# Attention and two MLPs on one core: TensorE takes the attention steps in pairs

**Profile.** How to read it: one execution, slowest core, us unless ns; L and a number is a source line. 1 busy time by engine, 2 the same in 40 slices (tenths; PEclk the granted TensorE clock), 3 DMA queues, 4 the chain that set the end, 5 groups by cost and what they waited for, 6 DMA issues and landing times.

```text
span 486.6 us, 8155 instructions
## 1 busy us (share of the span) xinstructions
PE 479.9 (99%) x3120; PEld 409.4 (84%) x3120; DVE 250.1 (51%) x659; ACT 149.6 (31%) x393; POOL 183.3 (38%) x260
## 2 busy tenths in 40 slices
PE   8999999999999999999999999999999999999997
PEld 7788878888988989989888888888888888888885
DVE  7778766687756757562434443334333443334330
ACT  5999974333251342431111111121111113111111
POOL 5688997999830050021999950000000000000000
PEclk9999999999999999999999999999999999999999
DMA  6988661400000006331000000020000002000002
GB/s 185 275 230 221 177 186 45 168 7 1 1 1 0 1 0 227 120 115 59 1 0 2 0 0 1 0 88 0 2 0 0 1 0 88 0 1 0 0 1 86
DMA packets 17208, 27.88 MB, mean 57 GB/s; under 512 B 1488, under 2 KB 8208, under 8 KB 17168
## 3 DMA queue, kind: packets, MB, share of 16 engines
q1 hardware_dynamic: 16352, 26.95, 18.4%
q10 hardware_dynamic: 816, 0.39, 0.3%
HBM read 24.20 MB, written 3.15 MB: 56 GB/s over the span
## 4 chain that ended last, share of the span: by engine, by line
PE 96%; ACT 2%; DVE 1%; POOL 1%; issue 0%; DVEq 0%; POOLq 0%; ACTq 0%
PE bank L695 27%; PE bank L712 27%; PE bank L587 14%; PE bank L614 14%; PE bank L545 5%; PE bank L528 5%; PE bank L511 3%; PE bank L599 2%; ACT pr L744 1%; ACT den L753 0%; ACT ostg L920 0%; DVE tab L1043 0%; DVE tab L1041 0%; DVE sb L1064 0%; DVE tab L1038 0%
## 5 line engine op out<-in xcount | busy, mean ns | idle before, releaser
L1227 DVE TENSOR_SCALAR gw<-bank,acol 128x512 f32<-128x512 f32 x48 | 36.0, 750 | 143.1 <-PE bank L695 142.7
L915 ACT ACTIVATE gh<-gw 128x512 fp32r<-128x512 f32 x48 | 30.2, 632 | 209.9 <-PE bank L712 206.9
L695 PE MATMUL bank<-xh,w1h 128*128 128x512 f32 x192 | 75.0, 391 | 0.0
L695 PE MATMUL bank<-xl,w1h 128*128 128x512 f32 x192 | 74.7, 389 | 0.0
L695 PE MATMUL bank<-xh,w1l 128*128 128x512 f32 x192 | 74.7, 389 | 0.0
L712 PE MATMUL bank<-w2h,gh 128*128 128x512 f32 x192 | 74.7, 389 | 0.0
L712 PE MATMUL bank<-w2l,gh 128*128 128x512 f32 x192 | 74.7, 389 | 0.0
L712 PE MATMUL bank<-w2h,gl 128*128 128x512 f32 x192 | 74.7, 389 | 0.0
L744 ACT ACTIVATE pr<-sb,nmx 128x168 f32<-128x168 f32 x96 | 40.5, 423 | 8.3 <-DVE nmx L1064 7.4
L614 PE MATMUL bank<-lnh,woh 128*128 128x384 f32 x128 | 42.9, 335 | 0.0
L614 PE MATMUL bank<-lnh,wol 128*128 128x384 f32 x128 | 42.8, 335 | 0.0
(11 more groups left out here) (100 smaller groups left out, 781.7 us busy)
## 6 DMA issues: line engine op xcount, KB each, us to landing
w_raw<-in_moe_w_in SPq DMA_DIRECT2D x4, 1024.0 KB, 6.9
w_raw<-in_moe_w_out SPq DMA_DIRECT2D x4, 1024.0 KB, 9.9
vw<-in_v SPq DMA_DIRECT2D x8, 384.0 KB
out<-ostg SPq DMA_DIRECT2D x12, 256.0 KB, 3.2
qT<-in_q SPq DMA_DIRECT2D x7, 384.0 KB, 4.9
kT<-in_k SPq DMA_DIRECT2D x7, 384.0 KB, 6.5
wi_raw<-in_moe_w_in SPq DMA_DIRECT2D x4, 512.0 KB, 7.7
wo_raw<-in_moe_w_out SPq DMA_DIRECT2D x4, 512.0 KB, 4.6
```

Of the source, the lines that this page charges most:

```text
L695: last = nc.tensor.matmul(gps[n % 4], w[:, q, kk, P * c:P * (c + 1)], x, start=(kk == 0 and w is w1h and x is hi), stop=(kk == KD - 1 and ...
L915: nc.scalar.activation(gh[n % GRING][:, :], gw[:, n % 2, :], ACT.Copy).then_inc(gh_ready, 1)
L1227: nc.vector.tensor_scalar(dst, src, 0.0, acol[:, f:f + 1], ALU.min, ALU.mult).then_inc(gneg_done, 1)
```

**Starting point.**

| | before |
|---|---|
| device time, median of 3 runs | 488.33 us (488.32 to 488.42) |
| span of the profiled execution | 486.6 us |
| PE busy | 479.9 us (99%) |
| DVE, ACT, POOL busy | 250.1, 149.6, 183.3 us |
| the chain that ended last | PE 96%, ACT 2%, DVE 1%, POOL 1% |
| lines of the attention on TensorE in that chain | L545 5%, L528 5%, L511 3% |

**Computes.**

```python
# q, k, v: (2, 8, 768, 64); n_global = 8, n_local = 96
scores = scale * np.matmul(q, k.transpose(0, 1, 3, 2))
keep = is_global | is_local          # key < 8, or 0 <= query - key < 96
dist = np.where(is_global & ~is_local, float(n_local), np.abs(rel))
scores = scores - slopes[:, None, None] * dist
scores = np.where(keep, scores, -1000000000.0)
a = np.exp(scores - np.max(scores, axis=-1, keepdims=True))
a = a / (np.sum(a, axis=-1, keepdims=True) + 1e-09)
x = np.matmul(a, v)                  # to (1536 tokens, 512)

h = x @ w_in                         # 512 -> 1024
e = np.exp(h - np.max(h, axis=-1, keepdims=True))
solu = h * e / (np.sum(e, axis=-1, keepdims=True) + 1e-09)
x = ((solu - mean) / np.sqrt(var + 1e-06) * g_ln) @ w_out

h = x @ w1                           # 512 -> 2048
out = (np.maximum(h, 0.0) + alpha * np.minimum(h, 0.0)) @ w2
```

**Change tried.** From the seventh step on TensorE takes two steps in a round: two scores, one transposes, two values, the other transposes. VectorE and ScalarE follow in an order to match; `pT` becomes three buffers instead of two, and their evacuation waits for values one step further back. GpSimd's splits sit one to a round (after steps 5, 7, ... 21, and the tokens' after 19 and 23). The sync engine holds the loads behind odd steps until `values(m-4)` is done. The warm-up between the first scores has 8 and 8 transposes instead of 8 and 16, and the first six steps have an order of their own. All bias tables from the third head on are made by GpSimd, where VectorE made the last two. The last scores use bank 3 and the MLP's `hps` swap banks. At the end both last evacuations of `pT` on VectorE come ahead of the MLP's first maxima.

```diff
--- before.py
+++ after.py
@@ -82,7 +82,9 @@
-    WARM_STEP = (8, 16)
+    WARM_STEP = (8, 8)
+    FIRST = 6
@@ -163,7 +165,7 @@
-        pT = at("pT", XH + 16384, [P, 2, 2, 2, 2, P])
+        pT = [at(f"pT{n}", off, [P, 2, 2, 2, P]) for n, off in enumerate((XH + 16384, XH + 20480, M2 + 28672))]
         TW = 2 * WIN
@@ -181,7 +183,7 @@
         lnl = at("lnl", M2 + 16384, [P, K1, WT], f32r)
-        eb = [at("eb0", M2 + 28672, [P, F1]), at("eb1", WK + 12288, [P, F1])]
+        eb = [at("eb0", WK + 16384, [P, F1]), at("eb1", WK + 12288, [P, F1])]
         solu_at = at("solu", M2 + 49152, [P, 4, F1])
@@ -199,16 +201,15 @@
         def sps(m, e, j):
-            bank = banks[3 if m % 2 and m < STEPS - 1 else 0]
+            bank = banks[3 if m % 2 else 0]
             return bank[:, j, WIN * e:WIN * (e + 1)]
-        hps = [banks[n][:, :, :].rearrange("p a n -> p (a n)") for n in (3, 0)]
+        hps = [banks[n][:, :, :].rearrange("p a n -> p (a n)") for n in (0, 3)]
         trps = [banks[1][:, n, :] for n in range(2)]
...
         g_ops = banks[2][:, 0, 0:P]
-        gps = [banks[n][:, w, :] for n in (3, 0) for w in range(2)]
+        gps = [banks[n][:, w, :] for n in (0, 3) for w in range(2)]
         ops2 = [banks[1 + n // 2][:, n % 2, :] for n in range(CTILES)]
@@ -308,6 +309,9 @@
                 sp.wait_ge(s_done, m + 1)
+                if m % 2:
+                    wait(sp, pv_done, m - LAG_V)
                 u, part = divmod(m, PER_PAIR)
@@ -375,9 +379,8 @@
-            pool.wait_ge(bias_dve, 1)
-            for h in range(2, 6):
+            pool.wait_ge(tab_ready, 1)
+            for h in range(2, H):
                 last = nc.gpsimd.tensor_scalar(bias[:, h, :], dist, -slope(h), 1.0, ALU.mult, ALU.mult)
@@ -435,8 +438,8 @@
-            IN_AT = {5: 0, 7: 1, 9: 2, 11: 3, 13: 4, 14: 5, 16: 6, 17: 7}
-            X_AT = {19: 0, 20: 1}
+            IN_AT = {5: 0, 7: 1, 9: 2, 11: 3, 13: 4, 15: 5, 17: 6, 21: 7}
+            X_AT = {19: 0, 23: 1}
             for m in range(STEPS):
@@ -501,7 +504,7 @@
-                wait(pe, max_done, 4 * (m if m == STEPS - 1 else m - 1))
+                wait(pe, max_done, 4 * (m - 1))
                 for e in range(2):
@@ -544,7 +547,7 @@
                                                     vw[0:ROWS, par, i, j, D * h:D * (h + 1)],
-                                                    pT[0:ROWS, m % 2, e, j, h, :], start=(h == 0), stop=(h == 1))
+                                                    pT[m % 3][0:ROWS, e, j, h, :], start=(h == 0), stop=(h == 1))
                 last.then_inc(pv_done, 1)
@@ -574,8 +577,12 @@
                 g, t = divmod(n, 2)
+                if n == 0:
+                    pe.wait_ge(wi_ready, 2 * (parts[-1] + 1))
+                    pe.wait_ge(xs_ready, parts[-1] // 2 + 1)
                 if parts[0] == 0:
-                    if t == 0:
+                    if t == 0 and n > 0:
                         pe.wait_ge(xs_ready, 2 * (g + 1))
@@ -630,34 +637,42 @@
-            for m in range(STEPS):
-                if m != LAG_V:
-                    scores(m)
-                if m == LAG_V - 1:
-                    scores(m + 1)
-                if m >= LAG_V:
-                    values(m - LAG_V)
-                elif 0 < m < LAG_V - 1:
-                    keep_busy(WARM_STEP[m - 1])
-                if m >= LAG_T:
-                    transposes(m - LAG_T)
-                if m == STEPS - 2:
-                    pe.wait_ge(max_done, 4 * m)
-                    pe.wait_ge(wi_ready, 2 * KD)
-                    up(0, parts=range(0, 2))
-                if m == STEPS - 1:
-                    up(0, parts=range(2, 4))
+            scores(0)
+            scores(1)
+            keep_busy(WARM_STEP[0])
+            scores(2)
+            keep_busy(WARM_STEP[1])
+            scores(3)
+            transposes(0)
+            scores(4)
+            transposes(1)
+            values(0)
+            transposes(2)
+            scores(5)
+            values(1)
+            transposes(3)
+            for m in range(FIRST, STEPS, 2):
+                scores(m)
+                scores(m + 1)
+                transposes(m - LAG_T)
+                values(m - LAG_V)
+                values(m + 1 - LAG_V)
+                transposes(m + 1 - LAG_T)
+            pe.wait_ge(max_done, 4 * (STEPS - 1))
+            up(0, parts=range(0, 2))
+            transposes(STEPS - 2)
             values(STEPS - 4)
-            transposes(STEPS - 2)
+            values(STEPS - 3)
+            up(0, parts=range(2, 4))
+            transposes(STEPS - 1)
             pe.wait_ge(max_done, 4 * STEPS)
             up(1, parts=range(0, 2))
-            values(STEPS - 3)
-            transposes(STEPS - 1)
-            up(1, parts=range(2, 4))
             values(STEPS - 2)
             values(STEPS - 1)
+            up(1, parts=range(2, 4))
@@ -753,9 +768,10 @@
             def evac_p0(m):
-                wait(act, pv_done, m - 1)
+                wait(act, pv_done, m - 2)
                 act.wait_ge(t_done, m + 1)
-                nc.scalar.activation(pT[0:FIRST_ROWS, m % 2, :, :, :, 0:HALF], ptps[0][0:FIRST_ROWS, :, :, :, :],
+                nc.scalar.activation(pT[m % 3][0:FIRST_ROWS, :, :, :, 0:HALF], ptps[0][0:FIRST_ROWS, :, :, :, :],
                                      ACT.Copy)\
@@ -815,9 +831,10 @@
-            nc.scalar.activation(pT[:, :, :, :, :, 0:HALF].rearrange("p a e j h n -> p (a e j h) n"),
-                                 ident[:, 0:1].to_broadcast([P, 16, HALF]), ACT.Copy, scale=0.0)\
-                .then_inc(pt_zeros_ready, 1)
+            for t in pT:
+                last = nc.scalar.activation(t[:, :, :, :, 0:HALF].rearrange("p e j h n -> p (e j h) n"),
+                                            ident[:, 0:1].to_broadcast([P, 8, HALF]), ACT.Copy, scale=0.0)
+            last.then_inc(pt_zeros_ready, 1)
             glob_keys(0)
@@ -855,17 +872,17 @@
             for m in range(STEPS):
-                if m % PER_PAIR == PER_PAIR - 1 and m + 1 < STEPS:
-                    glob_keys((m + 1) // PER_PAIR)
+                if m % PER_PAIR == 1 and m + PER_PAIR - 1 < STEPS:
+                    glob_keys(m // PER_PAIR + 1)
                 exps(2 * m)
...
                     evac_p0(m - LAG_T)
+            evac_p0(STEPS - 2)
             evac_x(STEPS - 4)
+            evac_x(STEPS - 3)
             b_exp(0)
-            evac_p0(STEPS - 2)
-            evac_x(STEPS - 3)
             evac_p0(STEPS - 1)
@@ -1042,20 +1059,12 @@
-            def last_bias():
-                for h in (H - 2, H - 1):
-                    last = nc.vector.tensor_scalar(bias[:, h, :], dist, -slope(h), None, ALU.mult)
-                last.then_inc(bias_dve, 1)
             def maxes(n):
-                    if u < H // 2 - 1:
-                        dve.wait_ge(bias_pool, u)
-                    else:
-                        dve.wait_ge(bias_dve, 1)
+                    dve.wait_ge(bias_pool, u)
                 wait(dve, exp_done, n - RING + 1)
@@ -1072,9 +1081,9 @@
             def evac_p1(m):
-                wait(dve, pv_done, m - 1)
+                wait(dve, pv_done, m - 2)
                 dve.wait_ge(t_done, m + 1)
-                nc.vector.tensor_copy(pT[0:ROWS, m % 2, :, :, :, HALF:P], ptps[1][0:ROWS, :, :, :, :])\
+                nc.vector.tensor_copy(pT[m % 3][0:ROWS, :, :, :, HALF:P], ptps[1][0:ROWS, :, :, :, :])\
                     .then_inc(p1_evac, 1)
@@ -1095,8 +1104,6 @@
             tables()
-            dve.wait_ge(tab_ready, 1)
-            last_bias()
             dve.wait_ge(route_ready, 1)
@@ -1158,29 +1165,38 @@
-            for m in range(2):
+            def step_maxes(m):
                 maxes(2 * m)
                 maxes(2 * m + 1)
+            step_maxes(0)
+            step_maxes(1)
             inverses(0)
-            maxes(4)
-            maxes(5)
+            step_maxes(2)
             inverses(1)
...
             inverses(2)
-            for m in range(LAG_T + 1, STEPS):
-                maxes(2 * m)
-                maxes(2 * m + 1)
+            for m in range(3, FIRST):
+                step_maxes(m)
                 if m >= LAG_V:
                     evac_x(m - LAG_V)
-                if m >= LAG_T:
-                    evac_p1(m - LAG_T)
+                evac_p1(m - LAG_T)
                 inverses(m)
+            for m in range(FIRST, STEPS, 2):
+                step_maxes(m)
+                evac_p1(m - LAG_T)
+                step_maxes(m + 1)
+                inverses(m)
+                evac_x(m - LAG_V)
+                evac_x(m + 1 - LAG_V)
+                evac_p1(m + 1 - LAG_T)
+                inverses(m + 1)
+            evac_p1(STEPS - 2)
             b_max(0)
-            evac_p1(STEPS - 2)
+            evac_p1(STEPS - 1)
             b_solu(0)
             b_norm(0)
-            evac_p1(STEPS - 1)
             b_max(1)
```

(2 more changed lines are left out.)

**Predicted.** The prediction took TensorE itself as the limit in the attention, with pauses at changes of kind to be saved. Its terms, 2.5 - 0.9 + 0.7 + 0.3 - 0.4 = 2.2 us saved, gave 486.1 us, range 484.6 to 487.9.

**Effect.** New time over old: 0.996, so close to no change.

| | before | after |
|---|---|---|
| device time, median (6 runs each) | 488.34 us (488.30 to 488.66) | 486.47 us (485.51 to 487.16) |
| ratio after to before | | 0.996, 95% interval 0.995 to 0.997 |
| span of the profiled execution | 486.6 us | 484.6 us |
| PE, DVE, ACT, POOL busy | 479.9, 250.1, 149.6, 183.3 us | 477.8, 248.5, 149.3, 184.8 us |

The change makes the kernel 1.87 us faster, and its times spread over 1.6 us where those of before spread over 0.4. The forecast was 486.1 us, 484.6 to 487.9.

What follows compares the result with a forecast made beforehand.

Steps and rivals of the forecast that it cites:

- A round was forecast at 5.25 us: Steady attention: two steps on TensorE fall from 5.53 to about 5.25 us, 0.28 less; nine rounds give 2.5 us.
- the estimate of the same 0.16 us for the values: Steady attention: the second of two values in a row saves 0.16 us, as the second scores do.
- 0.9 us were taken off: Steady attention: 0.9 us deducted because ScalarE has little to give and GpSimd and VectorE hand over within tighter limits.
- The start was to gain 0.7 us: Start: first maxima come about 0.5 us earlier and 8 warming transposes go, saving 0.7 us.
- The last scores were to save 0.3 us: End of the attention: the last scores no longer wait, saving 0.3 us.
- Behind the attention 0.4 us were to come back as a stall: Behind the attention: `up(2)` follows `up(1)` without values between; 1.07 us of room, nearly 2 taken, 0.4 us lost.
- The strongest rival: Attention: evacuations, normalisation and splits outlast TensorE's round by 0.15 us, start gains nothing, `up(4)` stalls 1 us: 490.4 us; slower 0.09.

**Why the prediction came out nearly right, and which terms missed.**

**Main cause.** The kernel became 1.87 us faster (488.34 to 486.47 us) because TensorE, which was never idle in the steady attention, changes less often between kinds of matmul. Taking two scores and two values in a row leaves four changes of kind in two steps instead of six and shortens two steps from 5.54 to 5.23 us; nine such rounds are 2.8 us. In two steps the pauses of the weight loads fell from 0.95 to 0.54 us, and the loads themselves grew from 4.58 to 4.69. With only this order undone on TensorE, and VectorE's that goes with it, and everything else of the change kept, the kernel took 488.36 us, the time of before (ratio 1.000, 0.9991 to 1.0009), and 2.85 us more than the changed kernel on the same chip. That the rate at which the other engines feed TensorE was the matter is excluded: no matmul of the nine rounds waits for another engine.

**What the pause is.** Weight loads stood idle 0.24 us from scores to values and 0.17 from values to transposes before the change; after it 0.24 from scores to transposes and 0.17 from values to transposes, at most 0.08 from transposes to values, from transposes to scores, and between equals. Behind a part of an `up`, with 512 moving columns, it is 0.35 to 0.36 us before and after the change, whether scores, values or transposes follow. So it hangs on what went before, and is the longer the more moving columns that has (64, 128, 168, 512: at most 0.08, 0.17, 0.24, 0.35 us), not on the semaphore waits, which `values` has in all of these places. The Trainium skill, "TensorEngine Tiling (Array Packing)", section "Key Properties", says that a change of tiling mode drains TensorE. This trace agrees for the changes that follow scores and values; those that follow transposes show next to nothing. That a drain is what the pause consists of is argued from the rows, not shown by a run of its own; no run changes the kind of matmul and keeps the tiling.

**Step by step.**

- A round was forecast at 5.25 us and is 5.23: 1.37 us for two scores in a row at the start carried over, and the estimate of the same 0.16 us for the values was 0.15. Right; 2.5 us forecast, 2.8 measured. Two savings of 0.16 us would already have made it 5.21 us, not 5.25, and so 2.9 us in nine rounds.
- 0.9 us were taken off because ScalarE, VectorE and GpSimd would be too tight. That step failed. ScalarE's waits for VectorE shrank only from 3.0 to 2.6 us over the nine rounds, and no wait for another engine reached TensorE. Slack of 0.26 us in a step was enough for 0.15 us less a step.
- The start was to gain 0.7 us, from earlier first maxima and from 8 warming transposes less. With TensorE's clock undisturbed it gained 0.61 (seventh scores at 21.41 us instead of 22.02). The transposes had no part in it: with all sixteen back the seventh scores start at 21.41 us too. In the profiled execution 0.60 us were gained up to 17.6 us and 1.13 lost after it at the 1.2 GHz level. This fall was not in the prediction at all. TensorE's idle time just before, 0.48, 0.68 and 0.53 us between 12 and 18 us, had grown by 0.55 us over the kernel before in the same stretch; but an undisturbed execution of the same kernel had 0.61, 0.70 and 0.53 us there and kept its clock, so the idle time alone does not decide it.
- The last scores were to save 0.3 us because they would no longer wait. The size was right by luck and the reason wrong. They held up TensorE no more than anything else did: the 0.35 us ahead of their weight loads is the pause behind an `up`, and after the change it stands, still 0.35 us, ahead of the transposes in the same place (its row names GpSimd's normalisation, but the same 0.35 us stand behind the next parts of `up` with no engine named). The first half of `up(0)` takes 2.96 us to the next matmul in both kernels. From `up(0)` to the start of `ln_transposes(0)`, one step's 2.77 us taken off before the change, it was 23.38 us and is 23.04, and this 0.34 us comes from fewer changes of kind: two values in a row once more (0.14), and `up(2)` directly behind `up(1)` (most of the other 0.20).
- Behind the attention 0.4 us were to come back as a stall. The size was 0.61: 0.39 at `up(4)` and 0.22 at `up(6)`. The 0.4 was not worked out: nearly 2 us taken from 1.07 us of room would have been 0.8 or 0.9. The reason given (the values no longer stand between `up(1)` and `up(2)`) was wrong: with those two values put back there the gaps stayed, 1.19 and 1.22 us behind the transposes. The chain starts at the end of `up(0)`, 78.5 us (77.9 before), runs through the first tile's statistics and ScalarE's normalisation, and TensorE now has 3.3 us less work between that end and `up(4)`. That reading is from the timelines; no run moved `up(0)`.
- The strongest rival, a chain longer than TensorE's round, did not appear.

The sum of what an undisturbed execution shows, 2.8 + 0.6 + 0.3 - 0.6, is 3.1 us, and such executions take 485.3 us, 3.0 less than before. The median of 486.47 stands 1.1 us above. So the mechanism of the gain was right, but that the forecast of 486.1 came so near is luck: a deduction for the wrong reason (0.9 us for tight engines) stood where disturbances on TensorE itself took about as much. These are the lower clock, which cost 1.1 us of TensorE's time in the profiled execution (another execution with the same mean clock of 0.996 lies only 0.2 us above the lowest), and pauses of 0.8 to 0.9 us that no semaphore explains.

**The clock and the warming.** Of the 35 executions with 8 transposes in the second warming stretch (the changed kernel and its variants) 17 have a mean granted clock of 0.996 or less; of the 11 with 16 none is under 0.999, nor is any of the 29 of the kernel before, which has 16 too, whose clock is on record. So in these runs the shorter warming let the clock fall in about half of the executions, and 8 more transposes kept it up. The time did not follow: the medians moved both ways (486.23 against 485.51 us with all loads, 486.03 against 486.70 with fewer), as the pauses stayed.

**What stays open.** The 0.8 to 0.9 us pause near 24 us is not caused by the loads of the MLP's weights: with three of four left out it stood in the same place. That at 45 us was seen in one profile only. A shortage of TensorE's own instructions would fit a pause in the middle of 16 matmuls without a wait, and so would the fact that in three kernels with a different number of warming transposes it stands ahead of the same weight load of the program; but no run tests it.

**What to carry to other kernels.**

Where an engine is busy all the time and has no semaphore wait, look at the small repeated pauses of its weight loads at each change of kind of matmul: a few tenths of a microsecond, times the changes, can be won by taking the work of two steps side by side, if buffers and the other engines' slack allow it; and compare how long two in a row took somewhere in the old trace, as that number carries over. When TensorE finishes earlier than the engines behind it, look for the next chain: here the maxima-to-statistics chain of the MLP became what TensorE waits for. Removing filler work at the start can change nothing in the chain of waits and still let TensorE fall to its lower clock (here in 17 of 35 executions, and in none of 11 with the filler back), so look at the granted clock of the first stretches in more than one execution.

**What the runs showed that was not expected.**

- The faster order spreads more: 485.3 to 488.2 us over 13 executions, where 24 of the kernel before lie at 488.3 to 488.7 but for two (488.99 and 489.86).
- The clock granted fell to 0.50 for 3 us after 6 us in which TensorE idled 1.7 us in three pieces, and cost 1.13 us; it did so in some executions of one and the same kernel and not in others (mean clock 0.996 in three of six, 1.000 in two), and in none of 11 with 8 more warming transposes; the undisturbed profiled execution had idled just as much (0.61, 0.70 and 0.53 us).
- TensorE paused for 0.57 us of weight loads in the middle of a group of values without a semaphore; the round with it was longer by 0.8 us, with 223 GB/s of loads from 15 to 25 us as with 256. It stood ahead of the same weight load of TensorE's program in three kernels.
